# Second layer's up projections by 15 products of combined blocks in place of 18 plain ones

**Trace summary.** How to read it: one execution, slowest core, us unless ns; L and a number is a source line. 1 busy time by engine, 2 the same in 40 slices (tenths; PEclk the granted TensorE clock), 3 DMA queues, 4 the chain that set the end, 5 groups by cost and what they waited for, 6 DMA issues and landing times.

```text
span 1090.1 us, 14852 instructions
## 1 busy us (share of the span) xinstructions
PE 1070.6 (98%) x5866; PEld 954.2 (88%) x5866; DVE 443.5 (41%) x843; ACT 330.3 (30%) x762; POOL 215.3 (20%) x192
## 2 busy tenths in 40 slices
PE   8989999999999999999999999999999999999997
PEld 7888999999888888888888888888888888888886
DVE  5687455664655545555433322222222222222221
ACT  3344333333332333233333332222222222221222
POOL 5364221232222223212103531000000010010000
PEclk9999999999999999999999999999999999999999
DMA  7341210220211212030014340010010100000000
GB/s 165 94 131 45 59 22 13 55 45 1 66 23 22 51 25 42 1 73 1 1 30 138 96 144 1 1 58 1 1 58 2 58 1 1 29 1 1 29 1 31
DMA packets 106874, 43.99 MB, mean 40 GB/s; under 512 B 76849, under 2 KB 102962, under 8 KB 106802
## 3 DMA queue, kind: packets, MB, share of 16 engines
q1 hardware_dynamic: 106802, 43.01, 15.2%
HBM read 33.56 MB, written 9.44 MB: 39 GB/s over the span
## 4 chain that ended last, share of the span: by engine, by line
PE 78%; issue 13%; POOL 6%; DVE 1%; ACT 0%; DMA 0%; POOLq 0%; SPq 0%; DVEq 0%; ACTq 0%
PE acc L1010 20%; PE ps_g L954 16%; PE ps_v L954 16%; PE ps_x L954 7%; PE ps_t L954 7%; PE ps_y L1010 3%; PE ps_t L912 2%; PE ps_y L934 2%; POOL w_lo L455 1%; PE ps_y L937 1%; POOL bonus L440 1%; POOL k_dec L429 1%; POOL r_dec L428 1%; POOL bonus L438 1%; PE ps_y L930 1%
## 5 line engine op out<-in xcount | busy, mean ns | idle before, releaser
L555 ACT CAST h_hi<-hid 128x512 fp32r<-128x512 f32 (+2 forms) x156 | 91.7, 588 | 299.5 <-DVE hid L754 298.1
L759 DVE TENSOR_TENSOR h_lo<-hid,h_hi 128x512 fp32r<-128x512 f32 (+2 forms) x156 | 116.6, 748 | 66.3 <-ACT h_hi L555 65.9
L754 DVE TENSOR_TENSOR hid<-ps_v,hid 128x512 f32<-128x512 f32 (+2 forms) x120 | 76.0, 634 | 165.0 <-PE ps_v L954 164.3
L954 PE MATMUL ps_g<-x_hi,w_hi 128*128 128x512 f32 (+2 forms) x360 | 138.1, 384 | 0.1
L954 PE MATMUL ps_v<-x_hi,w_hi 128*128 128x512 f32 (+2 forms) x360 | 138.2, 384 | 0.0
L954 PE MATMUL ps_g<-x_hi,w_lo 128*128 128x512 f32 (+2 forms) x360 | 133.5, 371 | 0.0
L954 PE MATMUL ps_g<-x_lo,w_hi 128*128 128x512 f32 (+2 forms) x360 | 133.3, 370 | 0.0
L954 PE MATMUL ps_v<-x_hi,w_lo 128*128 128x512 f32 (+2 forms) x360 | 132.8, 369 | 0.0
L954 PE MATMUL ps_v<-x_lo,w_hi 128*128 128x512 f32 (+2 forms) x360 | 132.6, 368 | 0.0
L549 ACT ACTIVATE hid<-ps_g 128x512 f32<-128x512 f32 (+2 forms) x120 | 66.9, 558 | 145.7 <-PE ps_g L954 145.7
L521 ACT COPY kT<-ps_t 64x128 f32<-64x128 f32 x182 | 47.3, 260 | 165.2 <-PE ps_t L907 164.1
(11 more groups left out here) (136 smaller groups left out, 2028.2 us busy)
## 6 DMA issues: line engine op xcount, KB each, us to landing
raw<-in_r SPq DMA_DIRECT2D x24, 192.0 KB, 3.0
raw<-in_k SPq DMA_DIRECT2D x24, 192.0 KB, 3.5
raw<-in_v SPq DMA_DIRECT2D x24, 192.0 KB, 3.7
y_stage<-y SPq DMA_DIRECT2D x6, 768.0 KB, 6.3
stage<-in_moe_w_gate SPq DMA_DIRECT2D x20, 192.0 KB, 2.7
stage<-in_moe_w_val SPq DMA_DIRECT2D x20, 192.0 KB, 2.8
stage<-in_moe_w_out SPq DMA_DIRECT2D x20, 192.0 KB, 3.3
out<-raw SPq DMA_DIRECT2D x5, 768.0 KB, 4.0
```

The source lines that it names most:

```text
L555: act.copy(h_hi[:, n % 2, 0:tokens(n)], hid[:, n % 2, 0:tokens(n)]).then_inc(hhi_done, 1)
L754: dve.tensor_tensor(hid[:, n % 2, 0:tokens(n)], src[:, 0:tokens(n)], hid[:, n % 2, 0:tokens(n)], ALU.mult).then_inc(hid_done, 1)
L759: dve.tensor_tensor(h_lo[:, n % 2, 0:tokens(n)], hid[:, n % 2, 0:tokens(n)], h_hi[:, n % 2, 0:tokens(n)].bitcast(f32), ALU.subtract).then_ ...
L954: last = pe.matmul(out_ap, lhs, rhs, start=(done == 0), stop=(done == total - 1))
```

**Starting point.**

- median of three runs: 1093.65 us (1091.5 to 1093.65)
- profiled execution, its own time: 1091.98 us
- its span: 1090.1 us
- TensorE busy: 1070.6 us, 98%
- VectorE busy: 443.5 us, 41%
- ScalarE busy: 330.3 us, 30%
- GpSimd busy: 215.3 us, 20%
- granted TensorE clock, mean: 0.997
- read from and written to device memory: 33.56 MB, 9.44 MB

**Reference program.**

```python
def _moe_ref(x, w_gate, w_val, w_out, rms_g):          # first layer
    rms = np.sqrt(np.mean(x * x, axis=-1, keepdims=True) + 1e-06)
    xn = x / rms * rms_g
    g = xn @ w_gate
    silu = g * (1.0 / (1.0 + np.exp(-g)))
    return silu * (xn @ w_val) @ w_out

def _moe2_ref(x, w_gate, w_val, w_out):                # second layer
    gate = 1.0 / (1.0 + np.exp(-(x @ w_gate)))
    return gate * (x @ w_val) @ w_out

def reference(**kwargs):
    attn_out = _attn_ref(...)   # (4, 8, 768, 48): recurrence y_t = r_t (S + u k_t v_t), S = w S + k_t v_t
    x = attn_out.transpose(0, 2, 1, 3).reshape(3072, 384)
    x = _moe_ref(x=x, **moe_kwargs)                    # 384 -> 1536 -> 384
    return _moe2_ref(x=x, **moe2_kwargs)               # 384 -> 1536 -> 384
```

**Modification.** The gate and value projections of the second layer are made for three slices and two groups of 384 tokens at a time. With x in three chunks of 128 features this is a 3 x 3 by 3 x 2 block product, 18 block products when made plainly. The kernel makes it with 15: each is a combination of weight blocks times a combination of input blocks, and the six outputs are sums of them. One such set is a run; 32 runs (16 pairs of gate and value) cover the layer. Some products are accumulated straight into a bank that holds another. For the rest ScalarE (nine a run) or VectorE (one) copies a bank to SBUF, and VectorE adds or subtracts the copy into another bank (ten a run). GpSimd makes the weight combinations during the first layer and they go to device memory; in the second layer they are streamed, five loads of 384 KB a run. The input combinations of 768 tokens are made once in eight runs: sums by GpSimd, 15 rounded parts by ScalarE, the rests by VectorE (8) and GpSimd (7). The down projection has the same matmuls as before, in six groups of nine for each pair, evicted by ScalarE and added up by GpSimd.

```diff
+J2 = 384
+SB2 = 2 * J2
+NSB = B * S // SB2
+CB2 = SB2 // P
+RANK = 15
+TRIPLES = NF // 3
+PAIRS2 = NSB * TRIPLES
+RUNS = 2 * PAIRS2
+PART = 3
+NPARTS = RANK // PART
+WSLOTS = 9
+SLICE = 18 * P
+NPREP = 4 * 2 * TRIPLES
+WEIGHTS_OF = ((0, 0, 1, 0, 0, 0, 0, 0, 0),
+              (0, 1, -1, 0, -1, 0, 0, -1, 0),
+              (0, 0, 0, 0, 1, 0, 0, 0, 0),
+              (1, 0, 0, 0, 0, 0, 0, 0, 0),
+              (0, 0, 0, 0, 1, 0, 0, 1, 0),
+              (0, 0, -1, 0, 1, 0, 0, 0, 0),
+              (1, 0, 0, 0, 1, 0, 0, 1, 0),
+              (0, 0, 0, 0, 1, 0, 0, 0, 1),
+              (1, 1, 0, 0, -1, 0, 0, 0, 0),
+              (0, 0, 0, 0, 1, 0, 1, 1, 0),
+              (0, 0, -1, -1, 0, 1, 0, 0, 0),
+              (0, 0, 0, 1, 0, -1, 0, 0, -1),
+              (-1, 0, 0, 1, 0, -1, 1, 0, -1),
+              (0, 0, 0, 1, 0, 0, 0, 0, 0),
+              (0, 0, 0, 0, 0, 1, 0, 0, 1))
+BLOCK_OF = {1: 2, 8: 3, 10: 5, 12: 0}
+SUMS = (0, 3, 5, 2, 6, 4, 7, 9, 11, 13, 14)
+OUT_ORDER = (1, 0, 3, 2, 4, 5)
...
+        up = (ps_t, ps_g, ps_y, ps_x, acc[0], ps_v)
+        rows_bank = (acc[1], acc[2])
+        x_parts = arena[:, 0:RANK * SB2].rearrange("p (n h t) -> p n h t", n=RANK, h=2)
+        w_ring = arena[:, RANK * SB2:RANK * SB2 + WSLOTS * PART * 2 * P].rearrange("p (g n h c) -> p g n h c", g=WSLOTS, n=PART, h=2)
+        copies = (r_fac[:, :], k_fac[:, :], u_all[:, :], g_all[:, :])
...
+            def load_w_part(g):
+                if g < WSLOTS:
+                    sp.wait_ge(out_done, N1 - NF + 5 + g // 3 + 1)
+                else:
+                    T, part = divmod(g - WSLOTS, NPARTS)
+                    sp.wait_ge(products, RANK * T + PART * (part + 1))
+                T, part = divmod(g, NPARTS)
+                sp.dma_start(w_ring[:, g % WSLOTS, :, :, :].rearrange("p n h c -> p (n h c)").bitcast(f32),
+                             w_parts[T % (2 * TRIPLES), :, part * PART * 2 * P:(part + 1) * PART * 2 * P]).then_inc(w_part_in[g % WSLOTS], 16)
...
+            def part_sums(i):
+                m = i // 4
+                half = part_sum[i % 2]
...
+                for n in range(part_size(i)):
+                    terms = [(x, part_in[:, q % KC, q // KC * P:(q // KC + 1) * P])
+                             for q, x in enumerate(WEIGHTS_OF[4 * (i % 4) + n]) if x]
+                    terms.sort(key=lambda term: -term[0])
+                    place = half[:, n * P:(n + 1) * P]
+                    if len(terms) == 1:
+                        last = pool.tensor_copy(place, terms[0][1])
+                    for e in range(1, len(terms)):
+                        if e >= 2:
+                            last.then_inc(prep_step, 1)
+                            prep_steps[0] += 1
+                            pool.wait_ge(prep_step, prep_steps[0])
+                        last = pool.tensor_tensor(place, place if e >= 2 else terms[0][1], terms[e][1],
+                                                  ALU.add if terms[e][0] > 0 else ALU.subtract)
+                last.then_inc(prep_sums, 1)
+
...
+            def input_sums(b):
...
+                total(0, x[:, 2, :], x[:, 4, :], ALU.add)
+                total(3, x[:, 1, :], x[:, 3, :], ALU.subtract)
+                total(5, s[0], x[:, 5, :], ALU.subtract, 1)
+                total(2, s[2], x[:, 3, :], ALU.subtract, 3)
+                total(6, x[:, 0, :], s[1], ALU.subtract, 2)
+                total(4, s[4], x[:, 2, :], ALU.subtract, 5)
...
+            def input_part_lo(b, n):
+                if b >= NSB:
+                    return
+                pool.wait_ge(xp_hi, RANK * b + n + 1)
+                pool.tensor_tensor(x_parts[:, n, 1, :], input_of(n), x_parts[:, n, 0, :].bitcast(f32),
+                                   ALU.subtract).then_inc(xp_lo_pool, 1)
...
+            def input_part_hi(b, n):
+                if b >= NSB:
+                    return
+                if b == 0:
+                    act.wait_ge(out_done, N1 - NF + n // 3 + 1)
+                    act.wait_ge(x_in, 16)
+                else:
+                    act.wait_ge(products, RANK * (2 * TRIPLES * b - 1) + n + 1)
+                    act.wait_ge(x_in, 16 * (b + 1))
+                if n in SUMS:
+                    act.wait_ge(x_sums, len(SUMS) * b + sums_before(n))
+                act.copy(x_parts[:, n, 0, :], input_of(n)).then_inc(xp_hi, 1)
+
+            def copy_up(T, c, u, product, sums, free):
+                act.wait_ge(products, RANK * T + product)
+                if sums:
+                    act.wait_ge(summed, 10 * T + sums)
+                if 10 * T + free > 0:
+                    act.wait_ge(summed, 10 * T + free)
+                act.copy(copies[(10 * T + c) % 4], up[u][:, 0:J2]).then_inc(copied_act, 1)
...
+            for p in range(PAIRS2 + 1):
+                T, ends, b = 2 * p, p % TRIPLES == TRIPLES - 1, p // TRIPLES + 1
...
+                copy_up(T, 1, 2, 3, 0, -2)
+                copy_up(T, 2, 1, 4, 0, -1)
+                copy_up(T, 3, 5, 5, 0, 0)
+                copy_up(T, 4, 3, 6, 2, 1)
+                copy_up(T, 5, 2, 8, 0, 2)
+                copy_up(T, 6, 4, 7, 4, 3)
+                copy_up(T, 7, 3, 11, 2, 4)
+                gate_out(p, 1, 9, 5)
+                gate_out(p, 0, 2, 7)
+                evict(p - 1, 0)
+                copy_up(T, 8, 2, 12, 8, 5)
+                evict(p - 1, 1)
+                copy_up(T, 9, 4, 13, 9, 6)
+                gate_out(p, 3, 14, 2)
+                gate_out(p, 2, 15, 8)
...
+                T = 2 * p + 1
+                copy_up(T, 1, 2, 3, 0, -2)
+                copy_up(T, 2, 1, 4, 0, -1)
+                if ends:
+                    input_part_hi(b, 0)
+                copy_up(T, 3, 5, 5, 0, 0)
+                if ends:
+                    input_part_hi(b, 1)
+                copy_up(T, 4, 3, 6, 2, 1)
+                if ends:
+                    input_part_hi(b, 2)
+                copy_up(T, 5, 2, 8, 0, 2)
+                if ends:
+                    input_part_hi(b, 3)
+                    input_part_hi(b, 4)
+                copy_up(T, 6, 4, 7, 4, 3)
+                if ends:
+                    input_part_hi(b, 5)
+                copy_up(T, 7, 3, 11, 2, 4)
+                if ends:
+                    input_part_hi(b, 6)
+                hidden_hi2(p, 1)
+                evict(p - 1, 3)
+                if ends:
+                    input_part_hi(b, 7)
+                hidden_hi2(p, 0)
+                if ends:
+                    input_part_hi(b, 8)
+                copy_up(T, 8, 2, 12, 8, 5)
...
+            def copy_first(T):
+                dve.wait_ge(products, RANK * T + 1)
+                if T >= 1:
+                    dve.wait_ge(summed, 10 * T - 3)
+                dve.tensor_copy(copies[10 * T % 4], up[3][:, 0:J2]).then_inc(copied_dve, 1)
+
+            def add_up(T, e, u, op, product, sums):
+                dve.wait_ge(products, RANK * T + product)
+                if e == 0:
+                    dve.wait_ge(copied_dve, T + 1)
+                else:
+                    dve.wait_ge(copied_act, 9 * T + e)
+                if sums:
+                    dve.wait_ge(summed, 10 * T + sums)
+                dve.tensor_tensor(up[u][:, 0:J2], up[u][:, 0:J2], copies[(10 * T + e) % 4], op).then_inc(summed, 1)
+
+            def value_out(p, u, product, sums):
+                dve.wait_ge(products, RANK * (2 * p + 1) + product)
+                dve.wait_ge(summed, 20 * p + 10 + sums)
+                dve.wait_ge(sig2_done, 6 * p + out_place(u))
+                dve.tensor_tensor(sig[:, u, :], up[u][:, 0:J2], sig[:, u, :], ALU.mult).then_inc(hid2_done, 1)
...
+            for p in range(PAIRS2):
+                T, ends, b = 2 * p, p % TRIPLES == TRIPLES - 1, p // TRIPLES + 1
...
+                T = 2 * p + 1
+                copy_first(T)
+                add_up(T, 0, 0, ALU.add, 2, 0)
+                add_up(T, 1, 3, ALU.subtract, 6, 0)
+                add_up(T, 2, 4, ALU.add, 7, 0)
+                if ends:
+                    input_part_lo(b, 0)
+                add_up(T, 3, 4, ALU.subtract, 7, 3)
+                add_up(T, 4, 1, ALU.add, 9, 0)
+                if ends:
+                    input_part_lo(b, 2)
+                add_up(T, 5, 5, ALU.add, 10, 0)
+                value_out(p, 1, 9, 5)
+                if ends:
+                    input_part_lo(b, 4)
+                add_up(T, 6, 0, ALU.add, 2, 1)
+                value_out(p, 0, 2, 7)
+                if ends:
+                    input_part_lo(b, 6)
+                add_up(T, 7, 2, ALU.add, 12, 0)
+                if ends:
+                    input_part_lo(b, 8)
+                add_up(T, 8, 4, ALU.subtract, 13, 4)
+                if ends:
+                    input_part_lo(b, 10)
+                value_out(p, 3, 14, 2)
+                value_out(p, 2, 15, 8)
+                if ends:
+                    input_part_lo(b, 12)
+                add_up(T, 9, 5, ALU.add, 10, 6)
+                value_out(p, 4, 13, 9)
 ```

(168 more changed lines are left out.)

478 lines of the change are left out of this document (341 added, 137 removed).

**Forecast.** The prediction took TensorE, by its pace of matmuls, to bound the second layer. It summed 1093.65 - 40 + 30 + 5 + 3 to about 1091 us, named 1089 us likeliest, and gave a range of 1066 to 1114 us.

**After the run.** Change in run time: -1.6%.

The changed kernel takes 1074.86 us (median of four runs, 1073.35 to 1076.07) against 1092.58 us before (1091.4 to 1093.65): a ratio of 0.984, with a 95% interval of 0.982 to 0.986, or 17.7 us less. The profiled execution took 1075.92 us, its span is 1074.1 us, 16.0 us less than before.

A forecast was written before the change was run, and what follows sets the result against it.

The forecast's parts named there:

- all four terms of the sum: Whole kernel: 40 us less matmul time, 30 more at token starts, 5 for entry and tail, 3 for preparation and small waits.
- better overlap: Where 768 new tokens begin, three places: overlap may be somewhat better, so the likeliest time is 1089 us.
- the term was 40 us: Second layer's up projections: 1296 matmuls of 512 columns, about 293 us, become 1440 of 384, about 253 us.
- banks come free in time: Second layer's runs of 12.7 us: ScalarE needs about 9.5 us and VectorE 8 us, hardly any waiting in most.
- The changes of tokens: Three places where 768 new tokens begin: that run and the next cost about 10 us more, 30 us in all.
- fifteen rounded parts of 768 columns, about 0.85 us each: ScalarE where new tokens begin: these parts come in one run, 12.8 us beside its other 9 us.
- about 1 us for each of VectorE's rests: VectorE where new tokens begin: eight rests of about 1 us, in order ahead of copies that TensorE waits for.
- Entry and tail: Entry to the second layer and the longer tail of the kernel: 5 us more.
- The preparation beside the first layer: Weight combinations GpSimd prepares beside the first layer, with small waits inside the runs: another 3 us.

**Why the direction and the range held, and the gain was four times what was forecast.**

I forecast a gain of about 5 us (1089 us, from 1066 to 1114) and 17.7 us were measured. Direction and range held; all four terms of the sum were mis-sized. The sum itself, 1093.65 - 40 + 30 + 5 + 3, is 1091.65 and not about 1091; the step from there to 1089 was a guess at better overlap.

**The main cause of the gain: the critical engine has fewer columns to work through.** Layer 2 at the pace of its matmuls fell from 448.8 to 399.4 us, by 49.4. The mechanism was forecast, the term was 40 us. I took the pace of 512 columns from nine matmuls of a value projection, 0.226 us; those of the gate start 0.232 us apart (801.52 to 803.61 us for nine in the kernel before, first line below), so 1296 of them took 297 us, not 293. And the 384-column matmuls came down from 0.176 to 0.1733 us in the new kernel: 1440 of them take 249.6 us, not 253. The down projections gained 2 us by that too. Why matmuls of one shape keep two paces in the old kernel was not tried. When three of the fifteen products were issued twice, every ordinary run grew by 1.56 us, exactly nine matmuls.

```profile
801.52 0.39 PE L954 MATMUL ps_x<-x_hi,w_hi 128*128 128x512 f32 x1
...
803.61 0.39 PE L954 MATMUL ps_t<-x_hi,w_hi 128*128 128x512 f32 x1
```

On the pace, the Trainium skill ("TensorE: Matmul & The Clock Gate", Back-to-back issue gap) gives N / 2.4 + 2.5 ns from one isolated matmul of N columns at full clock to the next, by which I estimate 162.5 ns for 384 columns and 215.8 for 512. The traces, where the matmuls come in a stream and each loads its own weights, have 173.3 ns, and 226 to 232 ns; the measurement decides.

**Ordinary runs wait for nothing.** I claimed that banks come free in time, with ScalarE busy 9.5 and VectorE 8 us of a run. That was right: an ordinary run takes 12.48 us, exactly 72 matmuls at 0.1733 us, with ScalarE busy 7.5 to 8.7 and VectorE 6.5 to 8.2 us of it.

**The changes of tokens cost 16.6 us, not 30, and by another engine.** A change of tokens is a place where the rounded parts and the rests of the next 768 tokens' input combinations are made; there are three, of two runs each. I had ScalarE's rounded parts as the largest load there. The step that failed is "fifteen rounded parts of 768 columns, about 0.85 us each". The parts have 384 columns: the scheme's two groups of tokens are separate blocks. A cast takes 0.52 us and the next starts 0.41 us after it, so the fifteen take ScalarE about 6 us and not 12.8. Nor do they set the place: with these casts cut to 8 columns the three changes still cost 16.7 us, as GpSimd's rests of hidden blocks then came late. With the rests of both VectorE and GpSimd cut to 8 columns the changes cost 3.9 us and the kernel took 1062.2 us in place of 1074.9. With VectorE's alone cut, 9.7 us (kernel 1068.2); with GpSimd's alone, 12.5 us (1067.6). Some of these sums contain stretches at half clock, 1.4 us each. Where none falls, one change costs 4.6 us, 2.8 with VectorE's rests cut, 3.1 with GpSimd's and 1.3 with both. So the rests set the place, and VectorE is the engine that TensorE waits for: 2.9 of the 3.3 us of waits listed at one change, the other 0.4 being for ScalarE. VectorE has eight rests in order ahead of its value multiplications and first copy, and those rests are in addition held up by GpSimd's instructions: 0.85 to 1.28 us on average for 18 of 24 in place of 0.55. With VectorE's rests cut to 8 columns, one took 0.15 us with GpSimd idle and 0.98 us beside it, ending within 0.03 us of GpSimd's instruction. I had about 1 us for each of VectorE's rests, near the measured 0.86 by luck, because two errors, the double width and the missing hold-up, cancelled.

The Trainium skill ("SBUF — State Buffer", SBUF: two separate sides) says that GpSimd shares a pair of SBUF ports with VectorE, that a VectorE instruction with two SBUF inputs needs it, and that whoever starts first holds it for its whole instruction. This case agrees: the rests, with two SBUF inputs, stretch to 0.85 us and more on average in three of five groups, while VectorE's additions into PSUM, with one SBUF input, keep 0.55 to 0.57 us beside the same GpSimd work.

**Entry and tail cost 17.4 us, not 5.** I had put 5 us for the way into the second layer and the longer end, from no row. 7.7 us went in the last block of the first layer. GpSimd made eleven input sums in one piece, from 579 to 591 us, ahead of one rest of a down weight; its store left at 592.3 us; ScalarE stood 5.5 us waiting for it, with the cast of an input part behind it; VectorE waited in order for that cast, with the rest of a hidden block behind it that had otherwise been ready; TensorE waited 4.3 us for this rest, and the granted clock was 0.5 for 6.8 us. With GpSimd's rest made between the sums this block took 5.7 us less, without any half clock, and the kernel took 1067.7 us, 7.1 less. Of the 2.0 us that stay, 1.1 are short waits for VectorE's rests of hidden blocks. The first three runs of the layer cost 5.3 us, of it 1.6 by half clock (the third run took 14.2 us, and 12.6 in those traces where none fell in it); 4.9 us lie at the end, a wait of 3.1 us for GpSimd's rest of the last hidden blocks and 1.6 us of half clock. These two are read from the trace, and no edit was aimed at them.

**The preparation beside the first layer cost nothing.** I had 3 us for it and for small waits. GpSimd's busy time from 160 to 560 us went from 92 to 209 us, and the last block of layer 1 began at 559.4 us against 560.1 before. In the traces of the experiments, which are the same kernel up to there, it began at 556.9 to 558.3 us, so no cost is to be seen, and the 0.8 us are no gain either.

Together: -49.4 + 16.6 + 17.4 - 0.8 is -16.2, the spans differ by -16.0. The four terms were off by 9.4, 13.4, 12.4 and 3.8 us. That they came to no more than 14 us together, because the cost at the entry and the end was too low where the others were wrong the other way, was luck, and so is part of the range's holding.

**What to carry to other kernels.**

When TensorE is full, fewer multiplications by a scheme that combines blocks before and after the product are paid out in full, as here, as long as each run's copies and additions fit beside the matmuls; what is given back lies at the seams, where an engine that works in order meets a second stream of work. At each seam look not for the engine with the most work but for what stands in its queue ahead of the instruction that the critical engine needs, and split long pieces (eleven sums) around short ones that others wait for. VectorE instructions with two SBUF operands should not be priced by their undisturbed duration where GpSimd is busy.

**What was unexpected in the hardware.**

- Half clock can follow short waits of TensorE. In the changed kernel the granted clock is 0.5 (1.2 GHz) in seven stretches of the span, of which the view by windows shows two below, one at the second change of tokens and one at the end; ahead of the first TensorE had stood for 2.3 us in two pieces within about 3 us, ahead of the other for 3.1 us at once. At the first change of tokens (where the next 768 tokens' input parts are made) the same waits were followed by no such stretch, and its second run is 1.4 us shorter. The 3.1 us at the end were followed by none either when three products of every run were issued twice. So a wait alone does not tell whether 1.4 to 1.6 us more are lost.

```profile
849.90:853.20 3.30, 3.30 (x11) 3.30 (x11) 2.26 (x4) 0.78 (x2) 3.30 (x5) 0.50 0.34 93
...
1058.10:1061.40 3.30, 3.30 (x12) 3.30 (x11) 0.00 (x0) 0.48 (x1) 0.65 (x2) 0.50 0.01 2
```

  In these windows TensorE counts as busy all the time; that it works at half pace shows only in the clock column and in 11 or 12 matmuls where 19 would fit. The Trainium skill ("TensorE: Matmul & The Clock Gate", What's actually happening) says that the throttled state is the default and that activity releases it. This trace agrees in both stretches shown: they follow idle time of TensorE, and the clock is whole again while it works on.
- A subtraction of 8 columns with two operands in SBUF took VectorE 0.98 us beside GpSimd and 0.15 us without it. It goes the other way too: around the second change of tokens of the changed kernel five GpSimd instructions of 384 columns took 1.31 to 1.33 us beside VectorE's rests, where their like take 1.01.
- ScalarE's durations overlap: a copy of 384 columns lasts 0.48 us, and the next starts 0.37 us after it, so its mean duration overstates its load by more than a quarter.
